# An expert layer in passes of one width: one width for experts 0 to 3 and another for the rest, picked as a pair out of 121

### What does this kernel compute?

```python
# retention: B, H, S, D = 2, 8, 768, 64
state = gamma * state + outer(k[t], v[t]); y[t] = scale * q[t] @ state
# experts: N, D, E, F = 1536, 512, 8, 1024; capacity is N // E * 2
logits = x @ w_gate
expert_idx = np.argmax(logits, axis=1)      # one expert per token
gate_w = softmax(logits)[chosen]            # tokens beyond capacity are dropped
h = np.maximum(x_e @ w1[e], 0.0)            # x_e: the tokens of expert e
out = gate_w * (h @ w2[e])
# dense, 512 -> 2048 -> 512
h = x @ w_in; g = h * sigmoid(h); return g @ w_out
```

### What was edited?

There are 11 widths now, and VectorE works out two: one for experts 0 to 3 and one for experts 4 to 7. TensorE finds the pair among 121 copies of the code by halving, and each copy has two loops, passes 0 to 3 and the rest. Passes 0 to 7 are now always the first 256 rows of experts 0 to 7 and any further rows come behind them. So the first gather within the passes and the loads of expert 1 no longer wait for the table, which is made later (after f = 3). The sum that gives the low part of the result moves from GpSimd to VectorE, where it is done during the next pass. At the start the first rows are split before the table of ids is filled, and TensorE reads the class before the last placement of rows.

```diff
-NARROW = (176, 192, 200, 208, 216, 224, 240)
-WIDTH_ORDER = (4, 3, 5, 2, 6, 1, 7, 0)
+NARROW = (184, 192, 196, 200, 204, 208, 212, 216, 224, 240)
+WIDTHS = NARROW + (WIDE,)
+HALF = EXPERTS // 2
...
+            for u in range(UNITS):
+                sp.wait_ge(lo_done, 2 * u + 2)
+                load_unit(u, experts[1, u, :, :])
             sp.wait_ge(table_done, 1)
-            n_pass = sp.value_load(passes[0:1, 0:1], min_val=EXPERTS, max_val=PASSES - 1)
-            n_more = sp.value_load(passes[0:1, 1:2], min_val=EXPERTS - 1, max_val=PASSES - 2)
-            with sp.Fori(0, n_more) as p0:
-                p = p0 + 1
+            n_rest = sp.value_load(passes[0:1, 3:4], min_val=EXPERTS - 2, max_val=MOST - 2)
+            n_more = sp.value_load(passes[0:1, 1:2], min_val=EXPERTS - 1, max_val=MOST - 1)
+            with sp.Fori(0, n_rest) as p0:
+                p = p0 + 2
                 e = sp.value_load(table[0:1, bass.ds(p, 1), 0], min_val=0, max_val=EXPERTS - 1)
                 for u in range(UNITS):
-                    sp.wait_ge(lo_done, STEPS1 * p0 + 2 * u + 2)
+                    sp.wait_ge(lo_done, STEPS1 * (p0 + 1) + 2 * u + 2)
                     expert_units(u, e)
...
-            pool.wait_ge(class_done, 1)
-            n_pass = pool.value_load(passes[0:1, 0:1], min_val=EXPERTS, max_val=PASSES - 1)
             pool.sem_inc(mid_done, 2 + 2 * LATER)
-            with pool.Fori(0, n_pass) as p:
-                pool.wait_ge(table_done, 1)
+            pool.wait_ge(id_table_done, 1)
+            pool.wait_ge(half_done, 2)
+            nc.gpsimd.tensor_copy(pick[:], id_table[:, TILES:TILES + WIDE // PART]).then_inc(pick_copied, 1)
+            pool.wait_ge(pick_copied, 1)
+            gather_rows(token_rows, pick, last_row)
+            pool.wait_ge(table_done, 1)
+            n_more = pool.value_load(passes[0:1, 1:2], min_val=EXPERTS - 1, max_val=MOST - 1)
+            with pool.Fori(0, n_more) as p0:
+                p = p0 + 1
                 at = pool.value_load(table[0:1, bass.ds(p + 1, 1), 1], min_val=0, max_val=PLACES)
-                pool.wait_ge(id_table_done, 1)
                 pool.wait_ge(half_done, 2 * p + 2)
                 nc.gpsimd.tensor_copy(pick[:], id_table[:, bass.ds(at, WIDE // PART)]).then_inc(pick_copied, 1)
                 pool.wait_ge(pick_copied, p + 1)
                 pool.sem_inc(gather_turn, 1)
                 gather_rows(token_rows, pick, last_row)
-                col = pool.value_load(table[0:1, bass.ds(p, 1), 2], min_val=0, max_val=TOKENS)
-                for i in range(2):
-                    ds = slice(2 * i, 2 * i + 2)
-                    pool.wait_ge(acc_read, 4 * p + 2 * i + 6)
-                    nc.gpsimd.tensor_tensor(mid_lo[:, ds, bass.ds(col, WIDE)], rest[:, ds, :], acc_cross[:, ds, :],
-                                            ALU.add).then_inc(mid_done, 1)
...
-            nc.vector.reduce_max(most[:], n_e, AX.X)
+            link(nc.vector.reduce_max(most[:], n_e.rearrange("p (h e) -> p h e", h=2), AX.X))
             link(nc.vector.tensor_tensor(over[:], n_e.unsqueeze(2).to_broadcast([PART, EXPERTS, NTHR]),
                                          ct[:, C_THR:C_THR + NTHR].unsqueeze(1).to_broadcast([PART, EXPERTS, NTHR]),
                                          ALU.is_gt))
-            link(nc.vector.tensor_tensor(above[:], most[:].to_broadcast([PART, len(NARROW)]),
-                                         ct[:, C_WIDTH:C_WIDTH + len(NARROW)], ALU.is_gt))
+            link(nc.vector.tensor_scalar(far_first[:], most[:, 0:1], float(WIDE), WIDE + 1.0, ALU.is_gt, ALU.mult))
+            link(nc.vector.tensor_tensor(most[:, 1:2], most[:, 1:2], far_first[:], ALU.max))
+            shape = [PART, 2, len(NARROW)]
+            link(nc.vector.tensor_tensor(above[:], most[:].unsqueeze(2).to_broadcast(shape),
+                                         ct[:, C_WIDTH:C_WIDTH + len(NARROW)].unsqueeze(1).to_broadcast(shape), ALU.is_gt))
             with nc.allow_low_precision("small whole numbers"):
                 nc.vector.reduce_sum(passes[:, 0:1], over[:], AX.XY)
-                nc.vector.reduce_sum(passes[:, 2:3], above[:], AX.X).then_inc(class_done, 1)
+                link(nc.vector.reduce_sum(level[:], above[:], AX.X))
+                nc.vector.scalar_tensor_tensor(passes[:, 2:3], level[:, 0:1], float(len(WIDTHS)), level[:, 1:2], ALU.mult,
+                                               ALU.add).then_inc(class_done, 1)
...
-            fill_ids()
             split_xT(0, 0)
             split_xT(0, 1)
+            fill_ids()
             split_half(1, 1)
             split_lo(2, 3)
+
+            def add_cross(p, col):
+
+                for i in range(2):
+                    ds = slice(2 * i, 2 * i + 2)
+                    dve.wait_ge(acc_read, 4 * p + 2 * i + 6)
+                    dve.wait_ge(mid_hi_done, 4 * p + 2 * i + 2)
+                    nc.vector.tensor_tensor(mid_lo[:, ds, bass.ds(col, WIDE)], rest[:, ds, :], acc_cross[:, ds, :],
+                                            ALU.add).then_inc(mid_done, 1)
...
+                    if f == LO_AHEAD and not between:
+                        add_cross(p - 1, last_col)
...
-            expert_pass(0, (list, place_passes, sort_places))
-            n_pass = dve.value_load(passes[0:1, 0:1], min_val=EXPERTS, max_val=PASSES - 1)
-            n_more = dve.value_load(passes[0:1, 1:2], min_val=EXPERTS - 1, max_val=PASSES - 2)
+            expert_pass(0, (list, list, list, place_passes, sort_places))
...
+                if g == EARLY:
+                    add_cross(n_more, last_col)
...
             place_late(TILES - 1, (0, 1))
+            pe.wait_ge(class_done, 1)
+            n_pass = pe.value_load(passes[0:1, 0:1], min_val=EXPERTS, max_val=MOST)
+            w_class = pe.value_load(passes[0:1, 2:3], min_val=0, max_val=len(WIDTHS) ** 2 - 1)
+            place_late(TILES - 1, (2, 3))
             place_ids(TILES - 1)
-            place_late(TILES - 1, (2, 3))
...
-            def passes_of(width):
-                with pe.Fori(0, n_pass) as p:
-                    run_pass(p, width)
+            def passes_of(both):
+
+                with pe.Fori(0, HALF) as p:
+                    run_pass(p, WIDTHS[both // len(WIDTHS)])
+                with pe.Fori(HALF, n_pass) as p:
+                    run_pass(p, WIDTHS[both % len(WIDTHS)])
                 for g in range(EARLY):
                     up2(g)
 
-            def by_width(classes):
-
-                n = classes[0]
-                with pe.If(w_class == n):
-                    passes_of((NARROW + (WIDE,))[n])
-                with pe.Else():
-                    if len(classes) > 2:
-                        by_width(classes[1:])
-                    else:
-                        passes_of((NARROW + (WIDE,))[classes[1]])
-
-            by_width(WIDTH_ORDER)
+            def by_widths(low, high):
+
+                if high - low == 1:
+                    passes_of(low)
+                else:
+                    middle = (low + high) // 2
+                    with pe.If(w_class < middle):
+                        by_widths(low, middle)
+                    with pe.Else():
+                        by_widths(middle, high)
+
+            by_widths(0, len(WIDTHS) ** 2)
```

More of the change, by code:

```diff
@@ L55 @@
 LATE = 9
+MORE = PASSES - EXPERTS
+MOST = EXPERTS + 5
 HBUF = 4
@@ L190, in build @@
         ZP = 8
-        run = sb("run", [PART, 4, ZP + EXPERTS])
+        run = sb("run", [PART, 4, 3, ZP + EXPERTS])
         over = sb("over", [PART, EXPERTS, NTHR])
         stack = sb("stack", [PART, 2, EXPERTS])
[L194 to L201, removed]
+        past = sb("past", [PART, MORE, EXPERTS])
+        pass_e = sb("pass_e", [PART, MORE])
+        picks = sb("picks", [PART, 2, MORE, EXPERTS])
+        vals = sb("vals", [PART, 2, MORE])
+        col0 = sb("col0", [PART, MORE])
+        d0 = sb("d0", [PART, MORE])
+        e_row = sb("e_row", [PART, MORE])
+        most = sb("most", [PART, 2])
+        far_first = sb("far_first", [PART, 1])
+        above = sb("above", [PART, 2, len(NARROW)])
+        level = sb("level", [PART, 2])
         table = sb("table", [PART, PASSES, TAB], I32)
         pick = sb("pick", [PART, WIDE // PART], U32)
-        passes = sb("passes", [PART, 3], I32)
-        ohoff = sb("ohoff", [PART, TILES, EXPERTS])
-        offsum = sb("offsum", [PART, TILES])
+        passes = sb("passes", [PART, 4], I32)
+        offs = sb("offs", [PART, 2, EXPERTS])
+        beyond = sb("beyond", [PART, EXPERTS])
+        ohoff = sb("ohoff", [PART, 2, TILES, EXPERTS])
+        offsum = sb("offsum", [PART, 2, TILES])
+        far = sb("far", [PART, TILES])
         compact = sb("compact", [PART, TILES], U32)
@@ L597, in _ @@
             act.wait_ge(class_done, 1)
-            n_pass = act.value_load(passes[0:1, 0:1], min_val=EXPERTS, max_val=PASSES - 1)
+            n_pass = act.value_load(passes[0:1, 0:1], min_val=EXPERTS, max_val=MOST)
```

(66 more changed lines are left out.)

### Where does the old version spend its time?

One profiled execution on the slowest core, in us unless ns is written; L12 is line 12 of the kernel. 1 busy time (PEld: TensorE's weight loads), 2 busy tenths in 40 slices (PEclk: granted clock), 3 DMA queues, 4 the chain that ended last, 5 costly groups with the idle time before them and its releaser, 6 DMA issues.

```text
span 528.5 us, 9308 instructions
## 1 busy us (share of the span) xinstructions
PE 505.3 (96%) x3352; PEld 440.4 (83%) x3352; DVE 306.2 (58%) x580; ACT 241.7 (46%) x435; POOL 130.0 (25%) x168
## 2 busy tenths in 40 slices
PE   5899988799999999999999999999999999999995
PEld 4787768789999999999888888888888888888884
DVE  2887887567776777767645344363443545534431
ACT  1334543567576675666733343343433434334220
POOL 2987632032250532514470000030000003000002
PEclk9999999899999999999999999999999999999999
DMA  7999543753746647557364332233322226200002
GB/s 244 385 275 356 182 150 134 295 193 154 269 173 252 221 162 273 195 192 266 91 143 93 120 119 80 81 139 128 131 81 79 79 92 224 84 0 1 1 1 79
DMA packets 15917, 82.17 MB, mean 155 GB/s; under 512 B 3262, under 2 KB 3646, under 8 KB 7440
## 3 DMA queue, kind: packets, MB, share of 16 engines
q1 hardware_dynamic: 12240, 75.02, 40.8%
q0 software_dynamic: 2832, 6.64, 3.4%
q10 hardware_dynamic: 816, 0.12, 0.2%
HBM read 76.72 MB, written 6.30 MB: 157 GB/s over the span
## 4 chain that ended last, share of the span: by engine, by line
PE 86%; DVE 5%; issue 3%; DMA 3%; POOL 1%; ACT 1%; POOLq 0%; SPq 0%; ACTq 0%; DVEq 0%
PE up_ps L1147 13%; PE up_ps L1148 13%; PE up_ps L1149 13%; PE acc_ps L1154 10%; PE acc_ps L1148 8%; PE acc_ps L1147 8%; PE acc_ps L1149 8%; PE acc_ps L1155 5%; DMA rows<-token_rows,pick 2%; PE y_ps L992 1%; PE tp_ps L1139 1%; PE y_ps L1017 1%; DMA tile_in<-qkv 1%; PE sc_ps L978 1%; PE x_ps L1027 1%
## 5 line engine op out<-in xcount | busy, mean ns | idle before, releaser
L783 DVE TENSOR_TENSOR w_lo<-stage,w_hi 128x1024 fp32r<-128x1024 f32 x110 | 138.1, 1260 | 1.3 <-ACT w_hi L577 1.3
L577 ACT CAST w_hi<-stage 128x1024 fp32r<-128x1024 f32 x112 | 115.8, 1041 | 8.9 <-DMA stage<-experts 8.9
L954 DVE TENSOR_TENSOR act_out<-up_ps,act_out 128x512 f32<-128x512 f32 x48 | 33.2, 692 | 138.6 <-ACT act_out L661 138.6
L661 ACT ACTIVATE act_out<-up_ps 128x512 f32<-128x512 f32 x48 | 28.8, 600 | 154.8 <-PE up_ps L1149 154.8
L1154 PE MATMUL acc_ps<-h_two,w_hi 128*128 128x432 f32 x256 | 83.4, 378 | 0.0
L1147 PE MATMUL up_ps<-mid_hi,w_lo 128*128 128x512 f32 x192 | 75.8, 395 | 0.3 <-DVE h_two L959 0.3
L1149 PE MATMUL up_ps<-mid_hi,w_hi 128*128 128x512 f32 x192 | 75.7, 394 | 0.0
L1148 PE MATMUL up_ps<-mid_lo,w_hi 128*128 128x512 f32 x192 | 75.7, 394 | 0.0
L1148 PE MATMUL acc_ps<-w_lo,h_two 128*128 128x512 f32 x192 | 75.2, 392 | 0.0
L1147 PE MATMUL acc_ps<-w_hi,h_two 128*128 128x512 f32 x192 | 74.9, 390 | 0.0
L1149 PE MATMUL acc_ps<-w_hi,h_two 128*128 128x512 f32 x192 | 74.7, 389 | 0.0
(11 more groups left out here) (151 smaller groups left out, 738.9 us busy)
## 6 DMA issues: line engine op xcount, KB each, us to landing
stage<-experts SPq DMA_DIRECT2D x32, 1024.0 KB, 4.9
stage<-dense SPq DMA_DIRECT2D x24, 1024.0 KB, 4.8
tile_in<-qkv SPq DMA_DIRECT2D x7, 1024.0 KB, 8.4
stage<-qkv SPq DMA_DIRECT2D x3, 1024.0 KB, 9.5
token_rows<-x_wt SPq DMA_DIRECT2D x12, 256.0 KB, 6.1
tile_in<-qkv SPq DMA_DIRECT2D x4, 512.0 KB, 5.1
rows<-token_rows,pick POOLq DMA_INDIRECT x18, 5.5
out_sb<-decay SPq DMA_DIRECT2D x1, 256.0 KB, 5.1
```

The source lines that it names most:

```text
L577: nc.scalar.copy(w_hi[:, ring, :, :], src).then_inc(hi_done, 1)
L661: nc.scalar.activation(act_out[:, g % 2, :], up_ps[:, g % 2, :], ACT.Sigmoid).then_inc(sig_done, 1)
L783: nc.vector.tensor_tensor(w_lo[:, ring, :, :], src, w_hi[:, ring, :, :].bitcast(F32), ALU.subtract).then_inc(lo_done, 1)
L954: nc.vector.tensor_tensor(act_out[:, g % 2, :], up_ps[:, g % 2, :], act_out[:, g % 2, :], ALU.mult).then_inc(silu_done, 1)
```

### What were the times without the change?

| what | value |
|---|---|
| median of three runs | 531.14 us |
| the profiled execution: time, span | 530.55 us, 528.5 us |
| TensorE busy | 505.3 us (96%) |
| expert passes, first to last matmul start | 76.1 to 256 us |
| TensorE busy in 76.1 to 98.1, in 98.1 to 120.1 | 17.34 of 22.00 us, 20.96 of 22.00 us |
| granted clock in the same two | 0.97, 0.95 |
| TensorE busy, VectorE busy in 164 to 186 | 22.00, 16.55 of 22.00 us |
| weight loads of TensorE held at issue, 76 to 121 | 2.4 us, 3 times, longest 1.2 |

### What happened to the run time?

Change in run time: +4.2%.

The changed kernel took 552.1 us (median of 4 runs, 551.52 to 552.92), against 530.87 us for the kernel before (median of 4 runs): a ratio of 1.0415, 95% interval 1.0396 to 1.0434. The profiled execution has a span of 551.1 us. The inputs picked the pair 196 columns (experts 0 to 3) and 216 (experts 4 to 7).

The account below looks back on a forecast made before the run. TensorE was taken as the bound in the expert passes. From 531.1 us, 4.5 came off for width and 4.5 for the first pass, and 2 was added for branches and seam: 524 us, range 518 to 531.

Parts of the forecast that it names:

- the cost of choosing among the 121 copies: Before the expert passes: seven branches at 0.3 us each beyond the hidden wait; with 1 us at the seam, 2 us in all.
- the strongest way to the slower side: Seven branches and the seam: far jumps fetch code at 1.5 to 2 us, about 14 us, giving 536; slower 0.09.
- Width: Expert passes: matmul time follows columns, 0.08 us per column and pass; narrower halves take 4.5 us off.
- The first passes: First expert pass: earlier gather removes TensorE's 3.9 us wait for the next expert's rows; some 4.5 us off with the lower clock.
- The seam between the two loops: After pass 3: the second loop starts cold, costing 1 us.
- Moving the sum to VectorE: Expert passes: adds some 1.5 us per pass to VectorE, busy 16.5 of 22 us, off the path.

### Why was the prediction wrong?

The prediction was 524 us within 518 to 531, faster with a chance of 0.85; the kernel took 552.1 us, 4% slower than the 530.87 of before.

**The main cause: jumps of TensorE into code that was not loaded.** Before the first expert pass of the changed kernel TensorE stands for 28.8 us, with no engine and no transfer that it waits for. On its way to the right one of the 121 copies it takes five branches, 5.8 us each. With the pair of these inputs compared first, all 121 copies and the early weight loads still in place, the wait was gone and the kernel took 525.33 us. With the tree turned round, so that two branches are taken instead of five, the wait was 11.9 us and the time 535.77 us. In the old kernel with its 8 copies, asking the right width last (seven taken branches) opened a wait of 28.1 us and gave 559.15 us. Number of copies, number of comparisons and distance do not explain these; the count of taken jumps does. The Trainium skill has a mechanism for it, in "Runtime: NRT & Kernel Launch", section "Instruction fetch mechanics": loading ahead is sequential, in blocks of 16 KiB, and a taken branch out of the loaded window stalls until its target is fetched. The traces agree: the queue that loads instructions moved 31 packets of 16 KB in the changed kernel and 21 with the pair asked first, 10 more for five jumps, and in the old kernel 29 instead of 19 for seven. The figure of the Trainium skill in "Advanced Engine Details and Errata", section "Control Flow Timing", about 108 ns for a compare-and-branch, does not hold for such a jump; here the measured 4.0 to 6.0 us decide.

**The step that failed** was the cost of choosing among the 121 copies: "seven branches" at "0.3 us a branch beyond what the wait for the transposed rows hides", and 1 us for a second loop, "2 us in all". (Seven at 0.3 and the 1 are 3.1 us; the sum comes to 2 only if the 1.2 us wait for the transposed rows of the old kernel is taken off.) It counted comparisons, of which there are seven, and priced them alike, where the runs showed a cost for the five that are taken, 5.8 us each and 28.8 in all. The mechanism was named as the strongest way to the slower side, but at 1.5 to 2 us per jump it had a third to a half of the 5.8 and 4.0 us measured, its 536 us are 16 short of the 552.1, and being slower at all was given a chance of 0.09. No row behind the 0.3 us or the 1.5 to 2 existed: the old kernel takes no jump on its way in with these inputs, so its trace could not price one.

**The clock behind the hole.** The first pass ran in part at the lower granted clock (0.69 on average in 104.06 to 115 us) and took 17.37 us up to its transposes, 1.8 us longer than the same pass without the hole (15.58). The prediction had no such term.

**Width: right direction, mis-sized.** It counted 0.08 us per column and pass, from the slope between 216 and 512 columns, and 4.5 us in all. The half with experts 0 to 3 fell to 196 columns and the other stayed at 216, which by that slope is 4 x 20 x 0.08 = 6.4 us. Measured, with the jumps on the way in taken out: 21.43 us a warm pass at 216 and 20.93 at 196, and 1.65 us for the four passes together. Single matmuls stay 0.11 us apart at both widths; only the pairs got shorter. A straight line between two widths was carried below the point where something else binds. What it is was not isolated; the weight loads are the likely one, since their records have no gap in the narrow passes (22.00 of 22.00 us, and 21.76 in passes of 216). The Trainium skill, "TensorE: Matmul & The Clock Gate", section "LDWEIGHTS (loading the stationary operand)", has a weight load take its columns divided by 1.2 in ns, by which 107 ns is an estimate for 128 columns. The trace agrees in the distance, 0.11 us from the start of one load to the next; the record of a single load lasts 0.19 us.

**The first passes: right, and worth somewhat more than said.** The gather of the second expert no longer waits for the pass table, and the 3.9 us wait for its rows disappeared. With both loops at 216 columns and no jumps on the way in, it took 60.1 us from the first matmul to the third transposes (135.19 - 75.08), where it was 65.7 (141.77 - 76.08). That is 5.6 us, not 4.5. Of these 3.2 us lie before the first transposes, which came after 15.86 us instead of 19.02, and 2.4 between the first and the second, 22.82 us instead of 25.24. The passes also began 1.0 us earlier, at 75.08.

**The seam between the two loops** was put at 1 us and cost nothing that the trace shows: with 216 columns in both loops the transposes on either side of it are 21.42 us apart, as elsewhere. **Moving the sum to VectorE** stayed off the path, as said: VectorE was busy 17.28 of 22 us while TensorE was busy 22.00.

**The way out of the copy.** Early in the dense layer the changed kernel has a new wait of 3.5 us that the profile books to VectorE's split. The split that these matmuls need had landed at 284.61 us (283.92 + 0.69), 3.1 us before the wait ended. It is the place where each copy jumps out, and with the pair asked first the wait is 6.9 us and booked to issue, so I read it as the fetch behind that jump. The old kernel has one such jump too, and its 0.3 us there end when that split lands, so the jump is hidden. In the 6 to 13 us up to that matmul the DMA engines were busy 3% in the old kernel, 65% in the changed one (3.5 us), and 94 to 97% in the three others (5.0 us with the tree turned round, 6.3 with both loops at 216 columns, 6.9 with the pair asked first). So a fetch held up by other transfers is a likely reason for the spread; no run isolated it.

**What the gains came to.** Without the jumps on the way in, the kernel took 525.33 against 530.48 us, 1% faster. In its trace the passes begin 2.3 us earlier (73.83; with both loops at 216 and the same code ahead of them it was 1.0, so part of this is scatter) and take 172.7 us, 7.2 less than the 180.0 of before, and the dense layer takes 3.8 us more. The prediction had 9 us of gains and 2 of costs, which gives 524. That this is near 525.33 is in part luck: the width was put too high (4.5 us for 1.65), the first passes too low (4.5 for 5.6), and the dense layer was not in the sum.

### What carries over to other kernels?

A branch that TensorE takes to code it has not loaded cost 4 to 6 us here on the way in, where nothing else was left for it to do, and a binary search takes several of them one after the other. The one jump out of a copy, with matmuls still ahead of it, cost nothing that shows in the old kernel and stood behind waits of 3.5 to 6.9 us in the others. Before choosing among copies, count the taken branches on the path of the likely inputs and put the likely copy behind the first comparison. Price a narrower matmul by the distance between starts at that width, since a slope from wider ones can run below a floor, here 0.11 us. When a cost is absent from the old trace because the old inputs never pay it, reorder the old kernel so that it does, and read it there.

### What I had not expected

- The kernel before holds the same cost, unseen: with its matching width moved from first to last of 8 it takes 28.7 us more (559.15 - 530.48, one run).
- A single matmul of 196 columns follows the one before it after 0.11 us, as at 216, while the pair of 392 and 196 fell from 0.31 to 0.29 us.
- The dense layer of the changed kernel takes 272.5 us, as before, in spite of its new 3.5 us wait and the slow matmuls behind it. The median record of its 512-column up matmuls lasts 0.390 us, where it lasted 0.394 before. No experiment looked for the cause.
